# DeltaNet outputs: the 64-column stationary of each matmul split into two blocks of 32 query tokens

### Which function is being tuned?

```python
# batch 4, 8 heads, 768 tokens, head_dim 48
for t in range(S):
    kt, vt, bt = (k_n[:, :, t], v[:, :, t], beta[:, :, t, None])
    y[:, :, t] = np.einsum('bhd,bhde->bhe', q[:, :, t], state)
    v_old = np.einsum('bhde,bhd->bhe', state, kt)
    state = state + bt[:, :, :, None] * np.einsum('bhd,bhe->bhde', kt, vt - v_old)

x = y as (3072, 384)
h = ((x @ w1) * (x @ w2)) @ w3          # d_ff 1024
x = h @ w_out
h = x @ w_in                            # then softmax-gated, normalised
return ln @ wo2
```

### What was edited?

Each matmul of `outputs` becomes two. Each takes 32 of the 64 query tokens as its stationary operand, with the same rows and the same moving operand as before, and writes its own 32 partitions of PSUM. The two sit at column positions 64*bb and 64*bb + 32 of the array, so that a (g, h) uses all four groups of 32 columns in turn. The waits, the order of the stages and the copies out stay.

```diff
                 for h in range(H):
                     for bb in range(2):
                         r = STACK[bb] if q >= NP else u_rows(bb)
-                        ins = pe.matmul(chain[g][u_rows(bb), hc(h)], z[r, par, bb, tile, h, :],
-                                        us[r, g, bb, hc(h)], start=True, stop=True)
+                        for place in range(2):
+                            to = slice(64 * bb + HB * place, 64 * bb + HB * (place + 1))
+                            ins = pe.matmul(chain[g][to, hc(h)],
+                                            z[r, par, bb, tile, h, HB * place:HB * (place + 1)],
+                                            us[r, g, bb, hc(h)], start=True, stop=True,
+                                            tile_position=(r.start, to.start))
                 ins.then_inc(y_done, 1)
```

### What does the profiler show before the change?

How to read it: one execution, slowest core, us unless ns; L and a number is a source line. 1 busy time by engine, 2 the same in 40 slices (tenths; PEclk the granted TensorE clock), 3 DMA queues, 4 the chain that set the end, 5 groups by cost and what they waited for, 6 DMA issues and landing times.

```text
span 723.4 us, 22393 instructions
## 1 busy us (share of the span) xinstructions
PE 703.5 (97%) x9652; PEld 629.3 (87%) x9652; DVE 425.6 (59%) x663; ACT 352.8 (49%) x656; POOL 152.0 (21%) x193
## 2 busy tenths in 40 slices
PE   7998899999999999999999999999999999999997
PEld 5656799999999999989999888888999999999987
DVE  1987685793794794883103444433666666666663
ACT  5367247347447446543445344542444444444443
POOL 2244151351351351342223000000000000000000
PEclk9999799999999999999999999999999999999999
DMA  9960332341432332341124955500000000000001
GB/s 310 334 217 26 141 114 85 110 126 55 141 109 72 110 117 73 114 132 46 46 75 155 290 160 165 157 0 1 23 22 23 22 22 22 22 19 20 21 19 33
DMA packets 41430, 67.73 MB, mean 94 GB/s; under 512 B 4288, under 2 KB 27968, under 8 KB 41344
## 3 DMA queue, kind: packets, MB, share of 16 engines
q1 hardware_dynamic: 38384, 61.62, 27.7%
q10 hardware_dynamic: 2960, 4.82, 1.8%
HBM read 47.55 MB, written 18.87 MB: 92 GB/s over the span
## 4 chain that ended last, share of the span: by engine, by line
PE 93%; DVE 2%; ACT 2%; issue 1%; DMA 1%; SPq 0%; ACTq 0%; DVEq 0%
PE ps L1490 31%; PE ps L540 14%; PE ps L504 14%; PE ps L517 13%; PE ps L1504 5%; PE ps L1448 3%; PE ps L529 3%; PE ps L1422 3%; PE ps L1374 2%; PE ps L1365 2%; PE ps L1405 1%; PE ps L1459 1%; PE ps L1434 1%; DMA kt<-in_keys 1%; PE ps L1473 1%
## 5 line engine op out<-in xcount | busy, mean ns | idle before, releaser
L951 POOL TENSOR_TENSOR msb<-asb 128x256 f32<-128x256 f32 x88 | 77.8, 886 | 199.3 <-ACT asb L1283 194.5
L1283 ACT COPY asb<-ps 128x512 f32<-128x512 f32 x96 | 55.9, 586 | 117.7 <-PE ps L1490 117.2
L291 POOL TENSOR_TENSOR stats<-stats,half 128x1 f32<-128x1 f32 x24 | 13.2, 549 | 291.1 <-DVE stats L451 291.1
L540 PE MATMUL ps<-woh,uth 128*128 128x384 f32 x192 | 64.7, 337 | 0.5 <-DVE utl L457 0.5
L540 PE MATMUL ps<-woh,utl 128*128 128x384 f32 x192 | 64.5, 336 | 0.0
L540 PE MATMUL ps<-wol,uth 128*128 128x384 f32 x192 | 64.3, 335 | 0.0
L331 ACT ACTIVATE e<-ps,stats 128x1024 f32<-128x1024 f32 x24 | 26.8, 1116 | 67.6 <-DVE stats L423 67.6
L457 DVE TENSOR_TENSOR utl<-ps,uth 128x512 fp32r<-128x512 f32 x48 | 31.1, 686 | 47.9 <-ACT uth L345 47.9
L1490 PE MATMUL ps<-xh,w1h 128*128 128x256 f32 x288 | 56.2, 304 | 0.0
L504 PE MATMUL ps<-mh,w34h 128*128 128x512 f32 x144 | 56.0, 389 | 0.0
L504 PE MATMUL ps<-ml,w34h 128*128 128x512 f32 x144 | 56.0, 389 | 0.0
(11 more groups left out here) (164 smaller groups left out, 1558.9 us busy)
## 6 DMA issues: line engine op xcount, KB each, us to landing
m_dram<-msb SPq DMA_DIRECT2D x42, 256.0 KB, 2.4
mrest<-m_dram SPq DMA_DIRECT2D x36, 256.0 KB, 5.9
kt<-in_keys SPq DMA_DIRECT2D x12, 512.0 KB, 5.1
vs<-in_vtok SPq DMA_DIRECT2D x12, 384.0 KB, 3.8
ks<-in_ktok SPq DMA_DIRECT2D x12, 384.0 KB, 4.5
out<-wst SPq DMA_DIRECT2D x48, 96.0 KB, 2.1
z<-in_queries SPq DMA_DIRECT2D x12, 256.0 KB, 3.9
mfirst<-m_dram SPq DMA_DIRECT2D x12, 256.0 KB, 5.9
```

What stands on the lines that cost most here:

```text
L540: ins = pe.matmul(ob[s], xx[:, j, k, :], w[:, 4 * j + k, :], start=(j == 0 and k == 0 and p == 0), stop=(j == 1 and k == 3 and p == 2))
L951: pool.tensor_tensor(stage(half, f)[:, f % 2, :], asb[:, f % 2, 0:HT], asb[:, f % 2, HT:2 * HT], ALU.mult).then_inc(product, 1)
L1283: act.copy(asb[:, f % 2, :], abbank[f % 2]).then_inc(a_kept, 1)
```

### How long did it take before?

| | before |
|---|---|
| time, median of 3 runs (lowest to highest) | 724.64 us (723.14 to 726.79) |
| profiled execution, time and span | 725.11 us, span 723.4 us |
| granted TensorE clock, mean | 0.993 |
| TensorE matmul busy | 703.5 us (97%), 9652 records |
| TensorE weight load busy | 629.3 us (87%), 9652 records |
| VectorE, ScalarE, GpSimd busy | 59%, 49%, 21% |
| TensorE's share of the chain that ended last | 93% |

### What did the forecast say?

TensorE was taken to bound the kernel; twelve shorter output blocks would save 2.9 to 4.8 us, less under 1 us for issue waits, net near 3.8 us. Forecast 720.8 us, range 717.5 to 727.

### Faster or slower?

Run time went up by 1.4%.

| | before | after |
|---|---|---|
| time, median (lowest to highest), 4 runs each on one chip | 723.89 us (722.74 to 726.79) | 734.12 us (732.70 to 736.38) |
| ratio, with 95% interval | | 1.0144 (1.0116 to 1.0172) |
| span of the profiled execution | 723.4 us | 733.4 us |
| granted TensorE clock, mean | 0.993 | 0.985 |
| TensorE matmul busy, records | 703.5 us, 9652 | 701.2 us, 10420 |

What follows compares the result with a forecast made beforehand.

Steps and rivals of the forecast that it cites:

- the bound: In the chain that ended last, TensorE runs its matmuls without a gap; twelve output blocks make about 24.4 us.
- the step: In the output blocks, time per record: 31 ns before, expected 12.7 to 14 ns with four positions of 32 columns.
- The expected saving: Over twelve output blocks, each taking 1.63 to 1.79 us in place of 2.03, 2.9 to 4.8 us saved.
- The reason given: In the outputs, sharing rows costs little; only two array positions take turns, each busy some 60 ns for a record.
- The slower way named: In the outputs, weight loads queue on shared rows: some 20 ns a record, 731 us; slower by over 0.5% had chance 0.18.
- under 1 us: Amount taken off for more issue waits, from 768 more pairs of load and matmul in dense bursts.
- its net of 3.8 us: Whole kernel: block saving less the instruction stream's price, near 3.8 us, just past 0.5%.
- the one wait of 0.46 us: Issue wait already behind an output block before the change, cited beside the price of the instruction stream.

### Why was the prediction wrong?

**What was right: the blocks.** The forecast was 720.8 us; it was 734.1 us against 723.9 us. The prediction held TensorE to be the bound, and it expected that four column positions of the array which take turns would bring the step from 31 ns to between 12.7 and 14 ns. Both held: it came to 11.8 ns, and a block of both batch pairs fell from 2.00 us to 1.51 us. The expected saving of 2.9 to 4.8 us was, if anything, small: twelve blocks at 0.5 us are 6 us. The reason given, that the number of positions in turn counts and shared rows don't, was borne out: with the same split matmuls ordered so that only two positions take turns, the step was 19.6 ns. Left out was that a stationary operand of 32 columns steps faster than one of 64 even at two positions (19.6 against 31 ns). The slower way named, weight loads queueing on shared rows at 20 ns a step, did not happen; that its 731 us lie near the measured time is chance.

**What failed: the price of the instruction stream.** The prediction set "under 1 us" against the saving for 768 more pairs of load and matmul in dense bursts, and its net of 3.8 us is the middle of the saving with nothing taken off. In fact TensorE stood still, waiting for nothing that the profile shows ("issue" in the chain that ended last), for 12.1 us more between the second output block and the last one. That is the main cause of the slowdown. TensorE's program arrives in packets of 16 KB, 127 pairs of weight load and matmul with what lies between. A wait opened where TensorE had used one up before the next was there. Before, an output block and `add_states` were 128 pairs in 2.86 us; after, they are 192 pairs in 2.37 us, so that the best part of a packet, or all of it, can lie in a burst and be used up in 1.5 to 1.7 us. Two of the waits show what a packet needed: 127 pairs were entered at 236.8 us (106 output records and the last 21 of the block ahead) and used up at 238.6, and the next ones began at 240.84 us, 4.0 us after; another time entry to resumption was 2.4 us (120 output records and 7 of `add_states` behind them, from 208.0 to 210.39 us). The transfers of the packets in the trace bear this out. In the ten waits of the profile after, in that stretch, the transfer of the next packet started 0.1 to 1.4 us after the last one was entered and took 0.9 to 1.4 us, and TensorE went on 1.2 to 1.7 us after its end. An early start is what made the short one of the two: the transfer began 0.1 us after the entry there, and 1.4 us after it in the other. That the entry is what asks for the packet is not shown. In the longest wait of the kernel before between 90 and 380 us, 1.47 us at 313.20 us, the transfer began only 3.8 us after the entry, though that packet had lasted for almost 5 us; what delayed it is open.

Three findings carry this. The waits stand 127 pairs apart, or a multiple. With 64 semaphore increments at the start of TensorE's program the wait in one block moved from behind 106 records to behind 73, and the time stayed at 734.2 us. With every instruction kept, but the 18 large matmuls of a fill put between the two output blocks, the waits between 56 and 380 us fell from 17.3 to 3.6 us, and the time from 734.1 to 717.8 us; the same order without the split took 725.2 us. The sign of the sum in the prediction was thus decided by a term that it had named and not worked out: the one wait of 0.46 us that it had seen, in `add_states` behind an old block, was the sign of a margin already used up, and the change took the rest. The numbers for it were in the rows: a packet's worth of pairs in 2.9 us with a small wait, and 1.5 us to come.

**What was missing: the clock.** That a wait of some 2 us costs more than its length was in no term. In the profile after, four stretches of 3.4 us at 1.2 GHz follow upon the longer waits, in which TensorE did nothing; the profile before has none between 90 us and the last output block. `add_states` took 1.46 us in one in place of 0.86 us. At most half of 4 x 3.4 us is lost, 6.8 us. Of the 7.4 us that neither blocks nor waits explain, 6.3 us lie in the four block periods with such a stretch. The other 1.2 us are spread over the six periods without one; the first records behind a wait step more slowly also at 2.4 GHz (21 in 0.45 us, where they take 0.25 us in the middle of a block). A kernel with as long waits in sum (19.4 us, the one with 64 semaphore increments put in) had only one such stretch between 90 and 380 us in its profile, of an execution of 740.2 us. So a long wait does not always bring one, and the division between waits and clock given here is that of one execution.

**What ran the other way.** The profiled execution reached the second output block 4.2 us earlier than before. Before, TensorE ran at 1.2 GHz from 75.8 to 86.0 us, in the first chunks' work; after, at 2.4 GHz. The two other kernels with unsplit outputs had 6.8 us at the low level there, and the seven with the split, in part or in full, 3.4 us or none. This may be why the split brings 7 us rather than 6 in an order without waits (721.3 against 728.3 us, 717.8 against 725.2 us). What links it to the split was not tried.

**The sum, put right.** Up to the second output block -4.2 us, the first block's saving in it. From there to the last block +14.6 us: ten blocks -4.9 us, issue waits +12.1 us, clock and slow steps behind the waits +7.4 us. The last block and what follows -0.5 us. Together that is +9.9 us, with +10.0 us between the two profiled spans and +10.2 us between the medians.

### What carries over to other kernels?

Splitting small matmuls over more column positions is worth it even when they share all rows, but it buys TensorE time with instructions, and their supply has a limit: here a packet of 127 pairs of load and matmul that was used up in 1.7 to 1.9 us cost a wait of 0.75 to 2.2 us (eight times), and two that were used up in 3.1 us still cost 0.5 to 0.6 us. Before adding instructions to a burst, count how many pairs stand in a row and in what time, and look for "issue" rows that are there already; then put long matmuls between the bursts, as few switches as it takes, which here turned a slowdown of 1.4% into a gain of 0.8%. When the order is moved as well, run the same order without the change, since the move had a price of its own (4 us for the fill cut in two, and 1.3 us for the whole fill in between, with an interval that starts at 0).

### What did the runs show of the hardware that was not expected?

- Issue waits of TensorE stood on a grid of 127 pairs of weight load and matmul, and 64 instructions put in ahead moved it by 33 pairs. The time from the entry into one packet to the first instruction of the next, where it waited, was 2.4 us in one place and 3.3 to 4.1 us in nine others. Of it, 0.9 to 1.4 us were the packet's transfer and 1.2 to 1.7 us lay between the end of the transfer and that instruction; the start of the transfer varied most, from 0.1 to 1.4 us behind the entry. Other traffic alone does not explain the length: in the wait of 2.15 us that ended at 151.42 us no other transfer started. What sets the start is open.
- Float32 matmuls of 128 rows by 32 columns at four column positions, all on the same rows, stepped at 11.8 ns a record with 48 moving columns, faster than 32-row ones at four positions with rows of their own (12.7 ns). The Trainium skill, page "TensorE: Matmul & The Clock Gate", section "Part 3: Packing small matmuls — row/col tiling", says that a weight load overlaps with matmuls in flight only when the row group differs. Here the step at two positions, 19.6 ns, fell to 11.8 ns at four with the row groups the same, so the measurement goes against a reading by which column positions on shared rows take turns without overlap.
- Small float32 blocks cost more when cut: 32 records took 1.07 us where 64 took 2.00 us, and the transposes of y took 0.81 us straight behind `add_states` and 0.66 us behind a fill.
